# y and the second token layer with tokens on the partitions, in place of channels on the partitions

## The edit

The four whole tiles of y are now made with 128 tokens on the partitions and all 512 channels as columns. The tail tile of 64 tokens is made with its high and low parts side by side as 128 columns of weights, and its two halves are added. The units t are gone: ScalarE and VectorE split y straight from the accumulator, and ScalarE copies it out a second time for the residual. The second token layer is also made by token tiles. Of u2, the rows are now stored as they stand, and VectorE's 32x32 transposes with DMAs of 32 columns make the copy with channels on the partitions; before, it was the other way round. The TensorE order of the last segment is shown; the other segments' lists change alike.

```diff
-        "g00 + g10 + g20 + g30 + g01 + g11 + g21 + g31 + y00 + y10 + y20 + y30 + y01 + t0 t1 y11 + y21 + y31 + a0 "
-        "t2 t3 a1 t4 a2 a3 a4 P0 P1 b00 P2 b10 P3 b20 P4 b30 b01 P5 b11 P6 b21 b31").split()
+        "g00 + g10 + g20 + g30 + g01 + g11 + g21 + g31 + y0 + y1 + y2 + y3 + y4 + a0 a1 a2 a3 a4 P0 P1 b0 P2 b1 "
+        "P3 P4 b2 P5 b3 P6 b4").split()
...
-        turn_at = [early[:, START["t1"] - START["w_out"] + i * S:START["t1"] - START["w_out"] + (i + 1) * S] for i in range(3)]
-        turn_at.append(gate[:, :, :].rearrange("p s n -> p (s n)"))
-        assert 3 * S <= SIZES["t1"] and 2 * HALF == S
+        gate_row = gate[:, :, :].rearrange("p s n -> p (s n)")
+        y_rows = [uy[:, t * DM:(t + 1) * DM] for t in range(NT - 1)] + [gate_row[0:TAIL, 0:DM]]
+        turn_at = [early[:, START["t1"] - START["w_out"] + t * DM:START["t1"] - START["w_out"] + (t + 1) * DM] for t in range(NT - 1)]
+        turn_at.append(gate_row[TAIL:P, 0:DM])
+        assert (NT - 1) * DM <= SIZES["t1"] and (NT - 1) * DM <= KD * S and DM <= 2 * HALF
...
-        u2_dram = nc.dram_tensor("u2_scratch", (P, KD, B * S), F32, kind="Internal").ap()
+        u2_dram = nc.dram_tensor("u2_scratch", (DM, B * S), F32, kind="Internal").ap()
...
+        def u_tiles(x):
+
+            m, h = halved(x)
+            first = m * S + h * HALF
+            return [t for t in range(NT - 1) if t * DM < first + HALF and first < (t + 1) * DM]
+
+        def stored(t, b):
+
+            return u2_stored[t], 16 * rows(t) // 32 * b
...
-                if kind == "st":
-                    for h in range(2):
-                        sp.wait_ge(*unit_free(("b", b, 10 * x + h)))
-                    sp.dma_start(u2_dram[:, x, b * S:(b + 1) * S], uy3[:, x, :]).then_inc(u2_stored[x], 16)
+                if kind == "sr":
+                    sp.wait_ge(*unit_free(("b", b, x)))
+                    sp.dma_start(rows_dram[b * S + x * P:b * S + x * P + rows(x), :], y_rows[x]).then_inc(rows_stored[x], 16)
...
-                if kind == "sr":
-                    sp.wait_ge(u2_turned, KD * b + x + 1)
-                    for i in range(4):
-                        sp.dma_start(rows_dram[b * S:(b + 1) * S, x * P + 32 * i:x * P + 32 * i + 32].rearrange("(j p) n -> p j n", p=32),
-                                     turn_at[x][32 * i:32 * i + 32, :].rearrange("p (j n) -> p j n", n=32)).then_inc(rows_stored[x], 16)
+                if kind == "st":
+                    sp.wait_ge(u2_turned, U2_TURNED["ut", b, x])
+                    for i in range(rows(x) // 32):
+                        at = b * S + x * P + 32 * i
+                        sp.dma_start(u2_dram[:, at:at + 32].rearrange("(j c) n -> c j n", c=32),
+                                     turn_at[x][32 * i:32 * i + 32, :].rearrange("c (j n) -> c j n", n=32)).then_inc(u2_stored[x], 16)
...
-                act.activation(xhl[:, 0, d, both[h]], gate[:, (GATE["sm", b, x] - 1) % 2, :], ACT.Copy).then_inc(gate_hi, 1)
-
-            def y_out(b, x):
-                m, h = halved(x)
-                act.wait_ge(*unit_full(("y", b, x)))
-                act.activation(uy3[:, m, both[h]], ps[:, BANK_OF["y", b, x], 0:HALF], ACT.Copy).then_inc(acc_act, 1)
-
-            def yt_high(b, t):
-                r = rows(t)
-                act.wait_ge(*unit_full(("t", b, t)))
-                act.activation(vn[0:r, 0, t, :], ps[0:r, BANK_OF["t", b, t], :], ACT.Copy).then_inc(yt_hi, 1)
+                src = gate[:, (GATE["sm", b, x] - 1) % 2, :]
+                if h == 1:
+                    act.activation(xtail[:, d, 0, :], src[:, HALF - TAIL:HALF], ACT.Copy)
+                act.activation(xhl[:, 0, d, both[h]], src, ACT.Copy).then_inc(gate_hi, 1)
+
+            def y_out(b, t):
+                act.wait_ge(gate_f, max(GATE["sm", b, 10 * m + h] for m in range(KD) for h in range(2) if t in u_tiles(10 * m + h)))
+                act.wait_ge(*unit_full(("y", b, t)))
+                act.activation(y_rows[t], ps[:, BANK_OF["y", b, t], :], ACT.Copy)
+
+            def y_tail_out(b):
+
+                act.wait_ge(*unit_full(("y", b, NT - 1)))
+                act.activation(vtail, ps[TAIL:P, BANK_OF["y", b, NT - 1], :], ACT.Copy).then_inc(y_tail, 1)
+
+            def y_high(b, t):
+                if t == NT - 1:
+                    act.wait_ge(*unit_free(("y", b, t)))
+                    act.activation(vn[0:TAIL, 0, t, :], y_rows[t], ACT.Copy).then_inc(yt_hi, 1)
+                    return
+                act.wait_ge(*unit_full(("y", b, t)))
+                act.activation(vn[:, 0, t, :], ps[:, BANK_OF["y", b, t], :], ACT.Copy).then_inc(yt_hi, 1)
...
-                    dve.wait_ge(rows_stored[KD - 1], 64 * b)
+                    dve.wait_ge(rows_stored[NT - 1], 16 * b)
+                    apart(dve)
+                    dve.wait_ge(*stored(NT - 1, b))
...
-                dve.tensor_tensor(xhl[:, 1, d, both[h]], gate[:, (n - 1) % 2, :], xhl[:, 0, d, both[h]].bitcast(F32), ALU.subtract) \
-                    .then_inc(gate_lo, 1)
-
-            def yt_low(b, t):
-                r = rows(t)
+                src = gate[:, (n - 1) % 2, :]
+                if h == 1:
+                    dve.tensor_tensor(xtail[:, d, 1, :], src[:, HALF - TAIL:HALF], xtail[:, d, 0, :].bitcast(F32), ALU.subtract)
+                dve.tensor_tensor(xhl[:, 1, d, both[h]], src, xhl[:, 0, d, both[h]].bitcast(F32), ALU.subtract).then_inc(gate_lo, 1)
+
+            def y_tail_sum(b):
+                dve.wait_ge(y_tail, b + 1)
+                dve.tensor_tensor(y_rows[NT - 1], ps[0:TAIL, BANK_OF["y", b, NT - 1], :], vtail, ALU.add).then_inc(acc_dve, 1)
+
+            def y_low(b, t):
                 dve.wait_ge(yt_hi, YT_HI["th", b, t])
...
-                dve.tensor_tensor(vn_low(t), ps[0:r, BANK_OF["t", b, t], :], vn[0:r, 0, t, :].bitcast(F32), ALU.subtract) \
-                    .then_inc(acc_dve, 1)
+                src = y_rows[t] if t == NT - 1 else ps[:, BANK_OF["y", b, t], :]
+                dve.tensor_tensor(vn_low(t), src, vn[0:rows(t), 0, t, :].bitcast(F32), ALU.subtract).then_inc(acc_dve, 1)
...
-            def residual(b, x):
-                m, h = halved(x)
-                dve.wait_ge(*unit_full(("b", b, x)))
-                dve.tensor_tensor(uy3[:, m, both[h]], ps[:, BANK_OF["b", b, x], 0:HALF], uy3[:, m, both[h]], ALU.add) \
-                    .then_inc(acc_dve, 1)
-
-            def turn_residual(b, m):
-
-                if b > 0:
-                    dve.wait_ge(rows_stored[m], 64 * b)
-                dve.wait_ge(acc_dve, ACC_DVE["te", b, 10 * m + 1])
-                dve.transpose(turn_at[m], uy3[:, m, :]).then_inc(u2_turned, 1)
+            def residual(b, t):
+                dve.wait_ge(*unit_full(("b", b, t)))
+                dve.tensor_tensor(y_rows[t], ps[0:rows(t), BANK_OF["b", b, t], :], y_rows[t], ALU.add).then_inc(acc_dve, 1)
+
+            def turn_residual(b, t):
+
+                dve.wait_ge(*unit_free(("b", b, t)))
+                if t < NT - 1:
+                    apart(dve)
+                    dve.wait_ge(*unit_full(("b", b, NT - 1)))
+                dve.transpose(turn_at[t], y_rows[t]).then_inc(u2_turned, 1)
...
-            def project(b, x, part):
-                m, h = halved(x)
-                acc = take_acc(("y", b, x)) if part == 0 else ps[:, BANK_OF["y", b, x], :]
+            def project(b, t, part):
+                acc = take_acc(("y", b, t)) if part == 0 else ps[:, BANK_OF["y", b, t], :]
                 for i in range(KG)[2 * part:2 * part + 2]:
-                    if b == 0 and x == 0:
+                    if b == 0 and t == 0:
                         pe.wait_ge(*piece_lo("o", i))
                         apart(pe)
-                    if m == 0:
-                        pe.wait_ge(gate_lo, GATE_LO["gl", b, 10 * i + h])
-                    ins = product(acc[:, 0:HALF], [w_out_s[:, s, i, m * P:(m + 1) * P] for s in range(2)],
-                                  [xhl[:, s, i, both[h]] for s in range(2)], i == 0, i == KG - 1)
+                    if t in (0, 2):
+                        pe.wait_ge(gate_lo, GATE_LO["gl", b, 10 * i + (t > 0)])
+                    if t == NT - 1:
+
+                        pe.matmul(acc, xtail[:, i].rearrange("p s n -> p (s n)"), w_out_s[:, 0, i, :], start=i == 0, stop=False, skip_group_check=True)
+                        ins = pe.matmul(acc[0:TAIL, :], xhl[:, 0, i, toks(t)], w_out_s[:, 1, i, :], start=False, stop=i == KG - 1,
+                                        skip_group_check=True)
+                        continue
+                    ins = product(acc, [xhl[:, s, i, toks(t)] for s in range(2)], [w_out_s[:, s, i, :] for s in range(2)], i == 0, i == KG - 1)
                 if part == 1:
                     ins.then_inc(acc_full, 1)
-
-            def y_transposes(b, t):
-                acc = take_acc(("t", b, t))
-                for m in range(KD):
-                    if t in (0, 2):
```

(125 more changed lines are left out.)

1 line of the change is left out of this document (removed), and 26 rows, old and new, of tables (ALL_SP, FIRST_DVE, LOOP_DVE).

## What the kernel has to compute

```python
# attention: batch 4, 8 heads, 576 tokens, head size 64; token t sees tokens t-63 to t
attn = softmax(scale * q @ k^T, masked) @ v                 # -> x: 4 x 576 x 512
# gated layer (w_in 512x1024, w_spatial 576x576, w_out 512x512)
h = maximum(x @ w_in, 0.0)
u, v = h[..., :512], h[..., 512:]
v_n = (v - mean(v)) / sqrt(var(v) + 1e-06)
v_s = einsum('ts,bsd->btd', w_spatial, v_n) + b_spatial[None, :, None]
y = (u * v_s) @ w_out                                       # 4 x 576 x 512
# token layers (w_tok1 576x256, w_tok2 256x576)
h = maximum(y.transpose(0, 2, 1) @ w_tok1, 0.0) @ w_tok2
u2 = y + h.transpose(0, 2, 1)
# channel layers (w_ch1 512x1536, w_ch2 1536x512)
return (u2 + maximum(u2 @ w_ch1, 0.0) @ w_ch2).astype(float32)
```

## The kernel as it stood

| | us |
|---|---|
| median of 3 runs | 646.09 (645.59 to 646.39) |
| the profiled execution, its own time | 646.47 |
| its span in the profile | 643.9 |
| TensorE (PE) busy | 635.5 |
| VectorE (DVE) busy | 438.3 |
| ScalarE (ACT) busy | 300.8 |
| GpSimd (POOL) busy | 140.9 |

### Profiler output for the unedited kernel

One profiled execution on the slowest core, in us unless ns is written; L12 is line 12 of the kernel. 1 busy time (PEld: TensorE's weight loads), 2 busy tenths in 40 slices (PEclk: granted clock), 3 DMA queues, 4 the chain that ended last, 5 costly groups with the idle time before them and its releaser, 6 DMA issues.

```text
span 643.9 us, 11558 instructions
## 1 busy us (share of the span) xinstructions
PE 635.5 (99%) x3915; PEld 589.4 (92%) x3915; DVE 438.3 (68%) x1079; ACT 300.8 (47%) x738; POOL 140.9 (22%) x238
## 2 busy tenths in 40 slices
PE   7999999999999999999999999999999999999997
PEld 7899999999999999989999989988889988998886
DVE  5887988687776777766473656776756775755534
ACT  6866466343573334743356234453344453333421
POOL 4551337521324321353009500000000000000000
PEclk9999999999999999999999999999999999999999
DMA  8848244486434872346520364242443422522412
GB/s 219 233 76 175 67 137 130 107 184 129 113 110 122 178 135 84 110 131 172 137 77 1 111 147 153 94 137 65 135 162 97 157 74 66 164 66 66 164 34 98
DMA packets 190873, 77.49 MB, mean 120 GB/s; under 512 B 127328, under 2 KB 177056, under 8 KB 190816
## 3 DMA queue, kind: packets, MB, share of 16 engines
q1 hardware_dynamic: 190816, 76.76, 44.8%
HBM read 55.49 MB, written 21.23 MB: 119 GB/s over the span
## 4 chain that ended last, share of the span: by engine, by line
PE 93%; SPq 2%; DMA 2%; DVE 1%; ACT 0%; issue 0%; POOL 0%; DVEq 0%; POOLq 0%
PE ps L1344 68%; PE ps L1455 13%; PE ps L1424 5%; PE ps L1394 4%; SPq L515 2%; PE ps L1524 1%; DMA early<-in_moe_w_spatial_dram 1%; DMA att<-in_q_dram 0%; PE ps L1350 0%; PE ps L1404 0%; PE ps L1470 0%; PE ps L1469 0%; PE ps L1443 0%; DMA out_dram<-front 0%; DVE front L1243 0%
## 5 line engine op out<-in xcount | busy, mean ns | idle before, releaser
L1344 PE MATMUL ps<-arena 128*128 128x512 f32 (+2 forms) x2052 | 386.3, 341 | 0.0
L1344 PEld LDWEIGHTS ps<-arena 128*128 128x128 f32 x2052 | 328.9, 188 | 29.3
L1344 PE MATMUL ps<-att_r,arena 128*128 128x384 f32 x504 | 101.5, 336 | 0.0
L1344 PEld LDWEIGHTS ps<-att_r,arena 128*128 128x128 f32 x504 | 90.1, 188 | 7.0
L1455 PE MATMUL ps<-arena 128*128 128x288 f32 (+1 forms) x560 | 89.4, 316 | 0.0
L1455 PEld LDWEIGHTS ps<-arena 128*128 128x128 f32 x560 | 80.4, 188 | 4.0
L707 POOL TENSOR_SCALAR att<-att,rinv 128x128 f32<-128x128 f32 x144 | 53.2, 388 | 108.9 <-DVE rinv L1045 108.8
L806 ACT ACTIVATE att<-att,nmax 128x128 f32<-128x128 f32 x144 | 55.9, 391 | 28.5 <-DVE nmax L1034 28.2
L917 ACT ACTIVATE xT<-ps 128x384 f32<-128x384 f32 x54 | 26.5, 491 | 56.0 <-PE ps L1344 56.0
L1219 DVE TENSOR_TENSOR arena<-front,arena 128x1792 fp32r<-128x1792 f32 x16 | 32.4, 2024 | 19.6 <-ACT arena L909 19.5
L1034 DVE CUSTOM_DVE_ANT_0 att<-ps,mask 128x128 f32<-128x128 f32 x144 | 33.1, 285 | 11.8 <-PE ps L1394 10.2
(11 more groups left out here) (115 smaller groups left out, 679.9 us busy)
## 6 DMA issues: line engine op xcount, KB each, us to landing
front<-in_moe_w_ch_dram SPq DMA_DIRECT2D x18, 512.0 KB, 4.6
prob_blocks<-att SPq DMA_DIRECT2D x27, 256.0 KB, 2.3
att<-prob_blocks SPq DMA_DIRECT2D x108, 64.0 KB, 2.0
u_scratch<-uy SPq DMA_DIRECT2D x16, 288.0 KB, 3.4
front<-in_moe_w_ch_dram SPq DMA_DIRECT2D x18, 256.0 KB, 2.7
front<-in_moe_w_ch_dram SPq DMA_DIRECT2D x36, 128.0 KB, 3.3
early<-u_rows SPq DMA_DIRECT2D x18, 256.0 KB, 5.2
att<-in_v_dram SPq DMA_DIRECT2D x16, 256.0 KB, 3.3
```

Source lines behind the costliest of these rows:

```text
L1344: ins = pe.matmul(dst, w[a], x[c], start=first and n == 0, stop=last and n == 2, skip_group_check=True)
```

## Timing with the edit

Run time went up by 0.95%.

| | us |
|---|---|
| before, median of 4 runs | 646.05 (645.59 to 646.39) |
| after, median of 4 runs | 652.23 (650.59 to 653.53) |
| ratio | 1.0095, 95% interval 1.0069 to 1.012 |
| profiled execution after: own time, span | 652.83, 651.0 |

The kernel became slower by 6.2 us. The prediction was 640.0 us, 6 us faster. The span of the profile grew by more, 7.1 us, because an execution's own time exceeds its span by 2.6 us before and by 1.8 us after in these two profiles.

What follows compares the result with a forecast made beforehand. TensorE was taken to bound the kernel, busy 635.5 of 643.9 us. Products and transposes fall from 21.3 to 19.7 us per batch, 6.3 us less over four batches; predicted 640.0 us, range 637.8 to 643.2.

Steps and rivals of the forecast that it cites:

- the forecast's 6.3 us: TensorE's matmul stream over all four batches: total computed gain, from 1.6 us less per batch.
- The sum of the products: TensorE's y, second token layer and dropped transposes, per batch: 21.3 us before, 19.7 us after, 1.6 us less.
- I expect almost all of the gain to arrive: Whole kernel: other engines get a little more work but none bounds, so nearly all of 6.3 us shows.
- The tail's chain: Four ScalarE and VectorE steps on y's 64-token tail, some 2.6 us, hide behind 5.5 us of first token layer.
- The strongest way to the other side: VectorE's first gate sum waits for a later turned store, 3 us in three batches: about 649 us; slower had chance 0.06.

## Afterwards

### Why the prediction was wrong

**The main cause.** The change made TensorE's own work shorter, by 1.7 us against 1.6 forecast in the one segment without attention. But the attention pieces woven between y, the first and the second token layer were put where they come before what they need, and so was the last tile of the first token layer, whose input VectorE split too late. TensorE waited, for 10.6 us by starts in the three segments with attention (1.98 + 2.30, 3.4, 2.9), and in the profiled execution lost about 2 us more to a lower clock, which set in after the first of these waits. Moving some of these pieces, the entries that feed them and the sum and split of y's tail, with every product and store as in the change, brought 652.2 us to 642.7, where the kernel before took 646.0 beside it. Those 9.6 us, from order alone, show the cause. Of the forecast's 6.3 us, only 3.3 arrived even so. In the three segments with attention, 0.6 of the computed 4.7 us arrived, and new waits there came to 3.5 us by starts; the other 0.6 us stays open.

**The sum of the products: right, where it can be seen alone.** The forecast took 0.1325 us for a product of 288 columns, 0.109 for a transpose and 0.229 for one of 512, and made 1.6 us less per batch. In the last segment, where no attention is woven in, the gain was 2.2 - 0.5 = 1.7 us. The whole gain is y's: with the transposes it became 2.1 us shorter by these rates, and the second token layer 0.5 us longer, because its tail of 64 tokens costs a full product of 512 columns.

**"I expect almost all of the gain to arrive": the step that failed.** This step put the waits of the new order at nothing, and they were 10.6 us. It was argued from TensorE's 99% busy share and from what the other engines do in sum. That share says that TensorE waited for almost nothing in the old order; it does not say how late each piece's feeders were. The fourth value product in the segment of the first y, the first of the three with attention, shows it. It multiplies block 3's probabilities, which VectorE turns and which then go out to DRAM and back. In the DMA queue the way out of block 4 stood ahead of the way back of block 3, before and after the change. So block 3 had to wait until VectorE had turned block 4: until 97.6 us before and 97.4 us after. TensorE came to the product at 102.84 us before, and at 99.27 us after. These are VectorE's transpose of block 4 and the value product in the kernel before:

```profile
96.89 0.71 DVE L1063 STREAM_TRANSPOSE att<-att 128x512 f32<-128x512 f32 x1 [1.31 <-PE ps L1424]
102.84 1.06 PE L1424 MATMUL ps<-att 128*128 128x128 f32 x8
```

And this is the changed kernel, its transpose and the DMA issues of the ways out (L600) and back (L606):

```profile
96.66 0.71 DVE L1096 STREAM_TRANSPOSE att<-att 128x512 f32<-128x512 f32 x1
...
92.97 4.80 SPq L600 DMA_DIRECT2D prob_blocks<-att  x2
97.81 3.85 SPq L606 DMA_DIRECT2D att<-prob_blocks  x8
```

The ways back of both blocks were issued from 97.81 us on, after the second way out, and one took 2.1 us (median) to land. With the first way back issued ahead of the second way out, and nothing else changed, this wait was gone, and the kernel took 649.6 us. The Trainium skill, "DMA: Bandwidth & Descriptors", section "Anatomy of one DMA — SWDGE (gpsimd) path", gives some 2.0 us as the fixed cost of one DMA issued from GpSimd. These are issued from SyncE and carry 64 KB each, and this trace's 2.1 us is close to it.

VectorE itself was slower there than its usual times, which the forecast did not count either. Just ahead of the transpose of block 4, while GpSimd ran three operations of its own, two of VectorE's took 1.27 and 1.25 us:

```profile
93.87 3.31 POOL L754 TENSOR_TENSOR arena<-early,arena 128x512 fp32r<-128x512 f32 x3
94.06 1.27 DVE L1114 CAST arena<-early 64x256 fp32r<-64x256 f32 x1
95.25 1.25 DVE L1076 TENSOR_SCALAR den<-psums 128x4 f32<-128x4 f32 x1
```

In the kernel before, the same two took 0.29 and 0.15 us, and VectorE idled 1.31 us ahead of that transpose. These 2.1 us more are about as long as TensorE's wait. No run took them away, so neither their cause nor their share in the wait is shown. The wait went, with the DMA order, while they were still there.

In each of the two later segments with attention the third value product came 4.1 us of y products after the second instead of 6.4 (18 x 0.229 against 48 x 0.1325). The lists of these segments did not only change as that of the last one did: the attention pieces stand at new places in them. TensorE waited 1.84 us, by starts, before it. It waited for ScalarE's copy, which stood in its queue behind two copies of y. With that copy moved ahead of them it still waited 0.88 us, for the probabilities. Six products of y put ahead of it, and six of the second token layer ahead of the last two, made the two segments 3.9 us shorter (167.6 us instead of 171.5), and the kernel took 647.7 us.

**The tail's chain: right in work, wrong in queue time.** The forecast gave the tail of y (its last 64 tokens, whose two halves are added and then split) four steps of 2.6 us in all, hidden behind 5.5 us of the first token layer. In the last segment that held: TensorE waits for none of them there. In the segment of the first y, the steps stood in VectorE's queue behind attention:

```profile
108.69 0.71 DVE L1096 STREAM_TRANSPOSE att<-att 128x512 f32<-128x512 f32 x1 [4.55 <-PE ps L1466]
...
110.52 0.68 DVE L1203 TENSOR_TENSOR gate<-ps,early 64x512 f32<-64x512 f32 x1
113.43 0.17 DVE L1076 TENSOR_SCALAR den<-psums 128x4 f32<-128x4 f32 x1 [2.24 <-ACT att L823]
...
114.87 0.76 DVE L1208 TENSOR_TENSOR arena<-gate,arena 64x512 fp32r<-64x512 f32 x1
```

These lines of VectorE's timeline give start, length, instruction and, in brackets, the idle time before it and what ended it. VectorE idles 4.55 us at the transpose of block 6 (L1096), which waits for a value product, while the tail's sum (L1203) behind it could have run since about 104 us, when ScalarE's copy for it was done. Behind the sum it idles another 2.24 us for ScalarE's work on block 7. The split (the last line) came at 114.87 us, 15.6 us after TensorE had finished y. With the sum moved ahead of block 6's transpose and the split ahead of the work on blocks 7 and 8, the split came at 110.75 us, TensorE's wait of 2.3 us was gone, and the kernel took 649.4 us.

**The strongest way to the other side: not what made it slower.** The forecast's rival was that VectorE's first gate sum of a batch would wait for the turned store out of the gate buffer, 3 us in each of three batches on TensorE, for some 649 us. VectorE did wait longer for that store, 2.4 us in total against 0.8, but TensorE waited for no gate sum in the changed kernel. With the other waits taken away by order it did, once, for 0.5 us. The forecast's direction of doubt was sound (a new late entry in a queue), but it looked at one entry instead of all those whose distance on TensorE had shrunk.

### What to carry to other kernels

TensorE was 99% busy in the old woven order because each attention piece stood far enough behind what feeds it. If you shorten the work between two such pieces, or move them, check for each piece the time from its feeder's end to its own start: that slack, minus the work taken out in between. If it comes out negative, it is a wait. Here moving the piece or its feeder took such waits away. Read each queue, too, for entries that are ready and stand behind one that is not.

### What was not expected of the hardware

In the changed kernel's profile the granted clock fell to a mean of 0.83 in two stretches of 10 us, after an idle 1.81 us (1.98 by starts). The same happened in the profile of the kernel with only ScalarE's copy moved, after an idle 2.70 us in the same place. But the clock stayed at 1.00 there in the profiles of three other kernels: one with idle times of 2.48 and 2.69 us, one with 3.00 us and one with 2.59 us. In the 30 runs of these five kernels, which all kept such waits, the mean clock was 0.992 to 1.000, and in all 18 runs of the two kernels without them it was 0.999 or 1.000. So a clearly lower clock was seen only in kernels with such waits, and not in each of their executions; what decides it is not shown.

The lower clock costs less than the 3.4 us by which the matmuls became longer, since TensorE would have waited for part of them. With the clock at 1.00 and the same order in this segment, the next string of gate inputs began 1.9 us earlier. The changed kernel's own runs took 650.59 us at a mean of 1.000 and 652.83 and 653.53 us at 0.995. The Trainium skill, "TensorE: Matmul & The Clock Gate", section "HAM oscillation — how this bites in real kernels", describes waits for DMAs after which the next matmuls run at half the clock. Two of these executions agree with it, and three show waits longer than 1.81 us without it.
